# A weight matrix transposed in blocks of 32x32 on VectorE instead of 128x128 on TensorE

**Profiler page.** One profiled execution on the slowest core, in us unless ns is written; L12 is line 12 of the kernel. 1 busy time (PEld: TensorE's weight loads), 2 busy tenths in 40 slices (PEclk: granted clock), 3 DMA queues, 4 the chain that ended last, 5 costly groups with the idle time before them and its releaser, 6 DMA issues.

```text
span 2024.6 us, 40259 instructions
## 1 busy us (share of the span) xinstructions
PE 1987.5 (98%) x16048; PEld 1663.0 (82%) x16048; DVE 1354.2 (67%) x2123; ACT 792.1 (39%) x1454; POOL 602.1 (30%) x873
## 2 busy tenths in 40 slices
PE   7899999999999999999999999999999999999999
PEld 5699999999887778888878888888877888888887
DVE  4677787774686777776786566655667665566556
ACT  4555555554534333333343333333334333333332
POOL 2376776770574777780020000000020000000000
PEclk9999999999999999999999999999999999999999
DMA  9444344331376676774434444443444344444442
GB/s 223 90 127 113 109 124 117 106 104 29 104 249 231 232 269 245 257 267 169 166 128 163 144 163 151 133 171 134 155 143 135 133 168 156 149 154 138 162 136 94
DMA packets 118521, 316.11 MB, mean 156 GB/s; under 512 B 11856, under 2 KB 45552, under 8 KB 118336
## 3 DMA queue, kind: packets, MB, share of 16 engines
q1 hardware_dynamic: 102432, 259.07, 39.6%
q0 software_dynamic: 14944, 53.68, 7.8%
q10 hardware_dynamic: 960, 0.79, 0.2%
HBM read 239.87 MB, written 71.27 MB: 154 GB/s over the span
## 4 chain that ended last, share of the span: by engine, by line
PE 91%; DVE 4%; issue 2%; ACT 2%; DMA 0%; DVEq 0%; SPq 0%; ACTq 0%
PE ps L1606 23%; PE ps L1608 23%; PE ps L1607 23%; PE ps L1410 5%; PE ps L1412 4%; PE ps L1411 4%; PE ps L1483 3%; PE ps L1433 2%; PE ps L1522 1%; PE ps L1524 1%; DVE tb L1333 1%; DVE h_lo L1301 1%; PE ps L1505 1%; DVE tb L1296 1%; DVE xs_lo L1109 0%
## 5 line engine op out<-in xcount | busy, mean ns | idle before, releaser
L1024 ACT ACTIVATE h_hi<-tb 128x512 fp32r<-128x512 f32 x378 | 238.9, 632 | 606.6 <-DVE tb L1333 565.5
L1606 PE MATMUL ps<-h_hi,w 128*128 128x512 f32 x1152 | 452.1, 392 | 0.9 <-DVE h_lo L1301 0.8
L1608 PE MATMUL ps<-h_hi,w 128*128 128x512 f32 x1152 | 452.0, 392 | 0.0
L1607 PE MATMUL ps<-h_lo,w 128*128 128x512 f32 x1152 | 450.4, 391 | 0.0
L825 ACT ACTIVATE tb<-ps 128x512 f32<-128x512 f32 x378 | 224.8, 595 | 342.7 <-PE ps L1608 331.3
L1301 DVE SCALAR_TENSOR_TENSOR h_lo<-tb,h_hi 128x512 fp32r<-128x512 f32 x382 | 272.0, 739 | 83.8 <-ACT h_hi L1024 81.0
L1296 DVE TENSOR_TENSOR tb<-ps,tb 128x512 f32<-128x512 f32 x252 | 172.9, 687 | 180.3 <-PE ps L1608 179.8
L1292 DVE TENSOR_TENSOR tb<-tb,ps 128x512 f32<-128x512 f32 x252 | 172.2, 685 | 174.2 <-PE ps L1608 173.8
L1333 DVE SCALAR_TENSOR_TENSOR tb<-tb,Pb 128x512 f32<-128x512 f32 x348 | 256.9, 738 | 25.0 <-DVE tb L1296 0.9
L1606 PEld LDWEIGHTS ps<-h_hi,w 128*128 128x128 f32 x1152 | 216.4, 188 | 50.0 <-issue 3.6
L1607 PEld LDWEIGHTS ps<-h_lo,w 128*128 128x128 f32 x1152 | 216.4, 188 | 47.7
(11 more groups left out here) (158 smaller groups left out, 3278.8 us busy)
## 6 DMA issues: line engine op xcount, KB each, us to landing
early<-w_rows SPq DMA_DIRECT2D x63, 1024.0 KB, 5.5
late<-w_rows SPq DMA_DIRECT2D x63, 896.0 KB, 5.2
w<-w_rows SPq DMA_DIRECT2D x128, 384.0 KB, 4.4
w_rows<-batch POOLq DMA_DIRECT2D x105, 384.0 KB, 3.2
w_rows<-w SPq DMA_DIRECT2D x64, 384.0 KB, 3.4
Pb<-p_rows SPq DMA_DIRECT2D x24, 512.0 KB, 6.2
w_raw<-w POOLq DMA_DIRECT2D x16, 576.0 KB, 5.7
w_raw<-w SPq DMA_DIRECT2D x16, 576.0 KB, 6.2
```

What stands on the lines that cost most here:

```text
L1024: nc.scalar.activation(h_hi[:, slot_of(G, b), :], tb[:, t_of(G, b), :], ACT.Relu).then_inc(h_hi_made, 1)
L1606: mm(o, w_hi, x_hi, start=start, stop=False, skip_group_check=True)
L1607: mm(o, w_hi, x_lo, start=False, stop=False, skip_group_check=True)
L1608: return mm(o, w_lo, x_hi, start=False, stop=stop, skip_group_check=True)
```

**Timings so far.**

- median of 3 runs: 2025.58 us (2024.67 to 2026.08)
- the profiled execution, its own time: 2026.38 us
- its span in the profile: 2024.6 us
- granted TensorE clock, mean over the span: 0.998
- busy: TensorE, VectorE, ScalarE, GpSimd: 1987.5, 1354.2, 792.1, 602.1 us

**Reference program.**

```python
def _moe_ref(x, w1, w2, w3, w_out):      # x: 3072 x 384, w1, w2: 384 x 1024, w3: 1024 x 1024, w_out: 1024 x 384
    a = x @ w1
    b = x @ w2
    h = a * b @ w3
    return h @ w_out
```

**Patch.** VectorE's transpose turns each block of 32x32 by itself and leaves the blocks where they stand. So that the result is still w3 with its columns on the partitions, the rows of w3 are loaded so that quadrant q of the partitions (32 of them) holds the columns 256 q to 256 q + 255, with row 32 m + i of the piece in partition 32 q + i; each piece takes four DMAs with runs of 1 KB where it was one with runs of 4 KB. The order of the contracted index becomes another one, and w_out is loaded in that same order, by quadrant, in four DMAs. One VectorE instruction of (128, 512) then writes w3T from the loaded tile directly; the PSUM banks, the copies by ScalarE and their semaphore fall away. VectorE takes the transposes of a slice behind that slice's level and the split of W.

```diff
--- before.py
+++ after.py
@@ -246,7 +246,6 @@
         tail_bank = lambda c: 2 + c
         up_bank = lambda n: 4 + n % 2
         W_bank = lambda f: 6 + f % 2
-        turn_bank = lambda i: 4 + i % 2
         x2_ps = lambda d: ps[:, 6 + d // 2, CT * (d % 2):CT * (d % 2) + CT]
         y_bank = lambda T, d: (7, 2, 3)[d] if T == 0 else 4 + d
         LG_BANK, GATE_BANK = 2, 3
@@ -260,8 +259,8 @@
             sem, ["w_loaded", "u_loaded", "consts_loaded", "left_loaded", "wout_loaded", "wg_loaded", "first_loaded", "p_stored"])
         p_loaded = [sem(f"p_loaded{i}") for i in range(PB)]
         w2_loaded = [sem(f"w2_loaded{i}") for i in range(2)]
-        k_set, k1_set, r_set, rp_set, rp_first, rp_begun, warm_set, w_set, u_set, cleared, w3_turned, w3T_copied = map(
-            sem, ["k_set", "k1_set", "r_set", "rp_set", "rp_first", "rp_begun", "warm_set", "w_set", "u_set", "cleared", "w3_turned", "w3T_copied"])
+        k_set, k1_set, r_set, rp_set, rp_first, rp_begun, warm_set, w_set, u_set, cleared, w3_turned = map(
+            sem, ["k_set", "k1_set", "r_set", "rp_set", "rp_first", "rp_begun", "warm_set", "w_set", "u_set", "cleared", "w3_turned"])
         W_made, W_hi_made, W_split, wab_hi_made, wab_split = map(
             sem, ["W_made", "W_hi_made", "W_split", "wab_hi_made", "wab_split"])
         ruk_made, diag_made, near_set, near_done, scored, r_scaled, k_scaled, decayed, rp_copied = map(
@@ -459,7 +458,9 @@
                 sp.dma_start(V[u % 2][:, :, :], v[b, CT * n:CT * n + CT, :].rearrange("(c p) d -> p c d", p=P)).then_inc(v_loaded[u % 2], 16)
 
             def load_w3(f):
-                sp.dma_start(w3_raw[f % RAW][:, :], moe_w3[P * f:P * f + P, :]).then_inc(w3_loaded[f % RAW], 16)
+                rows = moe_w3[P * f:P * f + P, :].rearrange("(m i) (q c) -> q i m c", i=SUB, q=NQ)
+                for q in range(NQ):
+                    sp.dma_start(w3_raw[f % RAW][SUB * q:SUB * q + SUB, :].rearrange("i (m c) -> i m c", m=NQ), rows[q]).then_inc(w3_loaded[f % RAW], 16)
 
             def load_wab(i, w):
                 own = w[0:2 * LAST * HD, :].rearrange("(t h e) f -> h e t f", h=2, e=HD)
@@ -481,7 +482,9 @@
             sp.wait_ge(k_loaded[0], PAIR_LOAD)
             sp.wait_ge(r_loaded[0], PAIR_LOAD)
             load_w3(0)
-            sp.dma_start(wout_raw[:, :, :], moe_w_out.rearrange("(j p) d -> p j d", p=P)).then_inc(wout_loaded, 16)
+            for q in range(NQ):
+                sp.dma_start(wout_raw[SUB * q:SUB * q + SUB, :, :],
+                             moe_w_out[NF * SUB * q:NF * SUB * (q + 1), :].rearrange("(j p) d -> p j d", p=SUB)).then_inc(wout_loaded, 16)
             load_w3(1)
             sp.wait_ge(scored, level_no(0, 0))
             sp.wait_ge(k1_set, 1)
@@ -870,12 +873,6 @@
                     act.wait_ge(up_done, NF * (u - 1))
                 copy(x01[u % 2][:, 0, :, :], y_ps[:, 0:CT * LAST].rearrange("p (g t) -> p g t", t=CT)).then_inc(x_copied, 1)
 
-            def copy_w3T(i):
-                act.wait_ge(w3_turned, i + 1)
-                if i >= TURNED:
-                    act.wait_ge(W_made, i // 2 - 1)
-                copy(w3T[i % TURNED][:, :, :], ps[:, turn_bank(i), :].rearrange("p (j f) -> p j f", f=P)).then_inc(w3T_copied, 1)
-
             def copy_W(f):
                 act.wait_ge(W_made, f + 1)
                 copy(W_hi[:, f, :], ps[:, W_bank(f), 0:D]).then_inc(W_hi_made, 1)
@@ -956,8 +953,6 @@
                     copy_a(n)
                 for f in W_in(s):
                     copy_W(f)
-                for i in turns_in(s):
-                    copy_w3T(i)
                 if 0 <= s - WAB_AT < 2 * KD:
                     copy_wab(s - WAB_AT)
                 if 1 <= u <= U:
@@ -1180,6 +1175,16 @@
                 dve.wait_ge(x_copied, u + 1)
                 low_part(x[:, 1, :, :], y_ps[:, 0:CT * LAST].rearrange("p (g t) -> p g t", t=CT), x[:, 0, :, :]).then_inc(x_split, 1)
 
+            def turn_w3(i):
+                f, half = divmod(i, 2)
+                if half == 0:
+                    dve.wait_ge(w3_loaded[f % RAW], 16 * (NQ) * (f // RAW + 1))
+                if i >= TURNED:
+                    dve.wait_ge(W_made, i // 2 - 1)
+                raw = w3_raw[f % RAW][:, :].rearrange("p (m b j) -> p b m j", m=NQ, j=SUB)
+                to = w3T[i % TURNED][:, :, :].rearrange("p b (m f) -> p b m f", f=SUB)
+                ve.transpose(to, raw[:, HB * half:HB * half + HB]).then_inc(w3_turned, 1)
+
             def split_W(f):
                 dve.wait_ge(W_hi_made, f + 1)
                 low_part(W_lo[:, f, :], ps[:, W_bank(f), 0:D], W_hi[:, f, :]).then_inc(W_split, 1)
@@ -1227,6 +1232,8 @@
                     make_ab(n)
                 for f in W_in(s):
                     split_W(f)
+                for i in turns_in(s):
+                    turn_w3(i)
                 if 0 <= s - WAB_AT < 2 * KD:
                     split_wab(s - WAB_AT)
                 if 1 <= u <= U:
@@ -1411,23 +1418,12 @@
                 mm(o, w_hi, x_lo, start=False, stop=False, skip_group_check=shared)
                 return mm(o, w_lo, x_hi, start=False, stop=stop, skip_group_check=shared)
 
-            def turn_w3(i):
-                f, half = divmod(i, 2)
-                if half == 0:
-                    pe.wait_ge(w3_loaded[f % RAW], 16 * (f // RAW + 1))
-                if i >= 2:
-                    pe.wait_ge(w3T_copied, i - 1)
-                for j in range(HB):
-                    rows = P * (HB * half + j)
-                    last = nc.tensor.transpose(ps[:, turn_bank(i), P * j:P * j + P], w3_raw[f % RAW][:, rows:rows + P], ident)
-                last.then_inc(w3_turned, 1)
-
             def make_W(m):
                 f, j = divmod(m, NF)
                 if m == 0:
-                    pe.wait_ge(wout_loaded, 16)
+                    pe.wait_ge(wout_loaded, 16 * (NQ))
                 if j % HB == 0:
-                    pe.wait_ge(w3T_copied, m // HB + 1)
+                    pe.wait_ge(w3_turned, m // HB + 1)
                 if j == 0 and f >= 2:
                     pe.wait_ge(W_split, f - 1)
                 last = mm(ps[:, W_bank(f), 0:D], w3T[m // HB % TURNED][:, j % HB, :], wout_raw[:, j, :], start=(j == 0), stop=(j == NF - 1))
@@ -1584,8 +1580,6 @@
                         score(u, k - 1)
                 for m in W_steps(s):
                     make_W(m)
-                for i in turns_in(s):
-                    turn_w3(i)
                 if 0 <= n + 1 < SLICES:
                     go_up(n + 1)
                 if 1 <= u <= U:
```

**Predicted.** TensorE's own work was taken to set the time from 15 us on, so early gains carry through. Terms: -4.8 (transposes) - 1.0 (copies) + 1.7 (w_out load and first transposes) = -4.1 us, giving 2021.5 us, range 2017 to 2027.

**Effect.** New time over old: 1.0032, so close to no change.

| | before | after |
|---|---|---|
| median of 6 runs each, us | 2025.42 (2024.48 to 2026.08) | 2031.86 (2026.89 to 2034.97) |
| ratio, 95% interval | | 1.0032 (1.002 to 1.0045) |
| span of the profiled execution, us | 2024.6 | 2033.2 |
| its own time, us | 2026.38 | 2034.95 |

The change makes the kernel slower, by 0.32%. The groups of instructions of the kernel after, 0 to 110 us (busy us, mean ns, idle before, releasers), beside the earlier trace rows: the transposes stand on VectorE now, and the products on TensorE, of which the two rows of L1429 tell, wait for a load and for them.

A forecast was written before the change was run, and what follows sets the result against it.

The forecast's parts named there:

- the first pair of transposes: VectorE's first two transposes, behind a level of its own work: not hidden, first product on TensorE about 1 us later.
- TensorE bounds the stretch from 15 us on: Where W = w3 times w_out is made, TensorE's work sets the time; removing its transposes wins about 4.8 us.
- One microsecond from ScalarE's copies: Three copies in the chain between 69 and 84 us go; weight copies behind start 0.6 us earlier each, 1 us in all.
- VectorE's transposes fit in its idle time: VectorE gets 16 operations of 128x512, estimated at 0.8 us each, 13 us, nearly all in its idle time.
- w_out costs the 1.3 to 2.6 us by which it is issued later: The w_out load lands as the first product starts; issued later, it costs about 1.7 us together with VectorE's first two transposes.
- The ring of w3 runs far enough ahead: w3 comes in pieces of 1 KB instead of 4 KB, but its buffers are loaded far enough ahead; no cost counted.
- The way to the other side: Early DMA queues nearly full until 60 us; w3 and next inputs late, TensorE waits some 8 us, 2030 us; slower 0.15.

**Why the prediction was wrong.**

The prediction was 2021.5 us, 4.1 us faster, with 2017 to 2027 us as its range; it took 2031.86 us, 6.4 us slower. Below, a ratio is that to the kernel before on the same chip, 1.0032 for the change; "the experts' first product" is the first of TensorE's products in the third stage, at 542.6 us before and 546.8 us after; R is an input of the attention, loaded for each unit of 256 positions on the queue that also loads w3.

**The main cause.** w3 and w_out, loaded by quadrant (32 partitions to a DMA), come in at 267 GB/s or less instead of 362 to 397 GB/s, in a stretch in which the DMA engines have hardly any room. With these loads put into the old kernel, and nothing else changed, it took 2032.38 us (ratio 1.0036); with the old loads in the changed kernel it took 2024.81 us (0.9993). So the loads cost 0.39% of the time, some 8 us, where the prediction had counted 1.7 us for w_out and the first pair of transposes together, and nothing for w3.

In the changed kernel most of it passes through what stands behind in the queue: R of the third unit lands at 76.4 us instead of 67.9. VectorE waits 2.37 us for it, TensorE 4.04 us for VectorE, and TensorE's products of W fall from 1.6 us behind the old kernel to 5.0 us behind. With the quadrant loads kept and the inputs of that unit loaded ahead of the last two pieces of w3 and of w2, the kernel took 2026.52 us (1.0001). It is not the only way: in the old kernel with the quadrant loads R landed 5 us before its use, and with four DMAs of whole rows, 32 partitions each, 0.3 us before, and both were slower all the same (1.0036 and 1.0024). By which waits the time was lost there is not shown in full.

**Step by step.**

- *TensorE bounds the stretch from 15 us on, so that work taken from it is time won, 4.8 us.* This step failed. The engine that was busy was read as the only limit, though the DMA was busy as well, at nine tenths or more of nearly every slice of 1.9 us up to 65 us. In the kernel before, R was there 4.5 us ahead of its use (67.9 and 72.4 us). With R no sooner there, that is about all that VectorE, and TensorE behind it, could run ahead. With the old loads the changed kernel was 9.2 us ahead at 60 us, at the first product of the attention's result; then VectorE waited 5.46 us for R, which had landed at 68.7 us, and by the experts' first product 1.8 us of the lead were left. In the time, 0.07% faster (-0.17% to +0.02%) can't be told from nothing.
- *One microsecond from ScalarE's copies.* It was sized as if the chain past 69 us stayed the same. It did not: with the old loads TensorE and VectorE waited for R there, and no gain of its own can be told for the copies.
- *VectorE's transposes fit in its idle time.* Right in the main: 16 at 0.70 us, 11 us in all, where 0.8 us each was estimated, and with the old loads TensorE waited only 1.3 us for them. That the first pair would hold up the first product by 1 us was wrong: with the old loads that product started at 18.66 us, at the time of before, directly behind a level's scores, and w_out had landed only some 0.3 us earlier.
- *w_out costs the 1.3 to 2.6 us by which it is issued later.* Right in kind, too small: the first product started at 22.2 us, 3.5 us later. The first of the four DMAs was issued at 10.54 us, 1.5 us later than the one before, and the last landed at 22.2 us, 11.7 us behind that issue, where the one DMA had taken 9.4 us for the same 1536 KB. The transfer itself had become slow, and only the issues had been counted. With w_out alone by quadrant the experts' first product came 3.4 us later than with neither.
- *The ring of w3 runs far enough ahead.* This is the step that turned the sign: the cost of w3's loads was put at nothing. With w_out alone by quadrant the ratio was 1.0002, with w3 too it is 1.0032, some 6 us more. VectorE waited 9.9 us for pieces of w3, and TensorE 2.2 us for the tiles that it turns. More than that, the question was not only whether w3 came in time but what came behind it: with R moved ahead VectorE still waited 9.7 us for w3, and the loss was gone.
- *The way to the other side: fuller queues make the next inputs late, 2030 us.* That is in the main what happened: behind the late R TensorE waited 4.0 us, and its next ten instructions for W took 5.75 us instead of 3.49, at a granted clock of 0.50. It was given a chance of 0.15. The slices that showed the DMA full, and the order of the loads in the code, were there to give it the larger one. The reason it named, four times as many pieces, is not the one: with four DMAs of 1 KB runs over all 128 partitions the kernel took 1.0003 of the time of before, with four DMAs of 4 KB runs over 32 partitions each 1.0024 (1.0014 to 1.0035). What costs is that a DMA fills 32 partitions only. (Such a DMA also reads w3 in another pattern, 32 whole rows where the other reads a quarter of 128 rows; no run takes the two apart.)

On this last point the Trainium skill, SBUF — State Buffer, section "Door 1: The DMA port swizzle", says that partitions 0 to 31 reach 8 of the 16 ports through which DMA writes, and gives 189 GB/s for them against 328 GB/s for all 128 at 1 MiB. By that rule, the traces agree: by quadrant no slice of the first 75 us is above 267 GB/s (other loads share them), and with w3 over all partitions there are slices of 345 to 397 GB/s. The section "Can I just issue two DMAs to hit both halves?" of the same page says that two concurrent DMAs to different halves go one after the other; here too the four quadrants in a row, which between them fill all partitions, stay at the low rate.

**What stays open.** At the experts' first product the changed kernel is 4.2 us behind, and 8.6 us at the end of the profiled execution, 6.4 us in the medians. The rest arises in the experts' stage, whose code the change does not touch. Moving the inputs ahead took 0.31% off by the ratios (6.3 us), but only 2.4 us by the experts' first product; whatever the rest is, chips and single executions included, it lies behind that mark too. Behind it the other kernels with block transposes took 0.1 to 3.8 us more than the profile of before too, the most of them one with a ratio of 1.0003; they ran on other chips, on which the kernel before itself was up to 2.4 us slower in the median. Whether the remainder is more than that was not tried.

**What to carry to other kernels.**

Before you take work from the busiest engine, look for the next limit: here an input of a coming unit landed 4.5 us before its use, which bounded the gain, and of the 35 slices of DMA up to 65 us only the first two and two around 28 us were not full. A layout that a cheaper transpose wants is paid for in the load: rate a load by how many partitions one DMA fills, not by its bytes and issues. And if a load gets slower, look at what stands behind it in its queue; here moving the next inputs ahead of weights that were not yet needed gave back 0.3%.

**What the runs showed of the hardware.**

- While w3 and w_out were loaded with 32 partitions to a DMA, whether in runs of 1 KB or of 4 KB, no slice of 1.9 us showed more than 267 GB/s, though four DMAs in a row fill all partitions; with w3 over 128 partitions the slices in which its fifth to seventh pieces come in show 345 to 373 GB/s with 1 KB runs, and 362 to 397 GB/s with 4 KB runs (in the kernel before).
- VectorE's transpose of 128x512 in fp32, with blocks read in a changed order, takes 0.70 us, about as its multiply of that shape (0.69 us undisturbed). TensorE's 128x128 transposes passed at 0.11 us each, 0.44 us for the same 128x512.
- VectorE's product of K and R (128x512, fp32, both inputs in SBUF) takes 0.69 us alone, and 1.52 us beside GpSimd's copy of R. Which of them is first matters: where the copy starts up to 0.07 us earlier, both products of a unit are slow (3.00 us for the two in the changed kernel, 76.46 and 76.44 us; 2.97 us in three of the runs in which R was not waited for). In the kernel before VectorE was first by 0.02 us and only the second was slow (2.13 us), and with the inputs moved ahead the copy came later and neither was (1.29 us). The Trainium skill, SBUF — State Buffer, section "SBUF: two separate sides", says that VectorE and GpSimd share a pair of ports that one instruction holds to its end; the durations agree with it.
